# Second products of a fused attention and two-layer MLP kernel as seven per step from pair four on, their weights prepared during pairs one to three

**Profile.** The page is one execution under the profiler, slowest core; times in us unless marked ns, Lnnn a source line. Parts: engine busy times, 40 slices in busy tenths (PEclk is TensorE's granted clock), DMA queues, the critical chain, the costliest instruction groups (busy, mean ns, idle before and its releaser), DMA issues.

```text
span 1498.4 us, 20608 instructions
## 1 busy us (share of the span) xinstructions
PE 1464.3 (98%) x7002; PEld 1222.7 (82%) x7002; DVE 807.6 (54%) x1308; ACT 539.8 (36%) x964; POOL 654.2 (44%) x519
## 2 busy tenths in 40 slices
PE   7798999999999999999999999999999999999999
PEld 7677778888788888888888888888888888888898
DVE  5556576856867547664464444534533633533444
ACT  4545354534434324332242223444322322322222
POOL 5677655748524234331331242888722313312211
PEclk9999999999999999999999999999999999999999
DMA  8998586765867766746655563486775585475595
GB/s 271 335 348 284 179 301 218 275 239 199 305 210 238 237 204 194 226 131 194 220 180 177 180 207 126 158 327 245 261 254 174 159 280 178 134 246 177 169 329 190
DMA packets 150630, 335.68 MB, mean 224 GB/s; under 512 B 12800, under 2 KB 30208, under 8 KB 142848
## 3 DMA queue, kind: packets, MB, share of 16 engines
q1 hardware_dynamic: 144432, 323.08, 64.3%
q10 hardware_dynamic: 6096, 11.28, 2.3%
HBM read 259.08 MB, written 75.24 MB: 223 GB/s over the span
## 4 chain that ended last, share of the span: by engine, by line
PE 86%; DVE 5%; ACT 3%; issue 3%; DMA 2%; POOL 2%; ACTq 0%; DVEq 0%; POOLq 0%
PE round L1649 13%; PE round L1652 13%; PE round L1651 13%; PE y_bank L1677 8%; PE y_bank L1679 8%; PE y_bank L1678 8%; PE third_bank L1649 5%; PE third_bank L1652 5%; PE third_bank L1651 5%; PE att_bank L1582 2%; ACT xops L1188 1%; PE round L1539 1%; PE round L1540 1%; PE round L1541 1%; DMA q_sb<-q 1%
## 5 line engine op out<-in xcount | busy, mean ns | idle before, releaser
L656 POOL TENSOR_TENSOR h<-hid,h 128x512 fp32r<-128x512 f32 (+1 forms) x156 | 200.7, 1288 | 517.0 <-ACT h L1145 516.9
L1649 PE MATMUL round<-xops,wring 128*128 128x512 f32 (+1 forms) x930 | 356.5, 383 | 3.2 <-DVE c L1377 2.8
L1652 PE MATMUL round<-xops,wring 128*128 128x512 f32 (+1 forms) x930 | 352.9, 379 | 0.0
L1651 PE MATMUL round<-xops,wring 128*128 128x512 f32 (+1 forms) x930 | 352.6, 379 | 0.0
L1442 DVE TENSOR_TENSOR y_sb<-y_sb,y_bank 128x512 f32<-128x512 f32 x232 | 158.5, 684 | 227.6 <-PE y_bank L1679 227.1
L1649 PEld LDWEIGHTS round<-xops,wring 128*128 128x128 f32 x930 | 174.9, 188 | 37.5 <-DVE c L1377 3.2
L1652 PEld LDWEIGHTS round<-xops,wring 128*128 128x128 f32 x930 | 174.9, 188 | 33.4
L1651 PEld LDWEIGHTS round<-xops,wring 128*128 128x128 f32 x930 | 175.0, 188 | 31.7
L1145 ACT ACTIVATE h<-hid 128x512 fp32r<-128x512 f32 (+1 forms) x156 | 95.4, 612 | 203.2 <-DVE hid L1403 125.0
L1677 PE MATMUL y_bank<-h,wout 128*128 128x512 f32 x384 | 151.8, 395 | 0.0
L1679 PE MATMUL y_bank<-h,wout 128*128 128x512 f32 x384 | 149.8, 390 | 0.0
(11 more groups left out here) (198 smaller groups left out, 2549.3 us busy)
## 6 DMA issues: line engine op xcount, KB each, us to landing
wring<-kept SPq DMA_DIRECT2D x216, 512.0 KB, 4.0
wout<-kept_o SPq DMA_DIRECT2D x36, 1024.0 KB, 6.2
wring<-kept SPq DMA_DIRECT2D x108, 256.0 KB, 3.3
stage<-x_dram SPq DMA_DIRECT2D x32, 512.0 KB, 5.9
kept<-wring SPq DMA_DIRECT2D x9, 1792.0 KB, 9.5
kept<-wring SPq DMA_DIRECT2D x12, 1024.0 KB, 6.3
raw<-w_g SPq DMA_DIRECT2D x21, 512.0 KB, 5.6
x_dram<-y_sb SPq DMA_DIRECT2D x36, 256.0 KB, 4.2
```

The lines of the kernel that those rows point to most:

```text
L656: pool.tensor_tensor(h[:, t, 1, 0:cols], hid[:, t, 0:cols], h[:, t, 0, 0:cols].bitcast(F32), ALU.subtract).then_inc(h_lo_ready, 1)
L1649: pe.matmul(dst[:, 0:g.cols], hi, x1, start=(i in (1, 5) and c == 0), stop=False, skip_group_check=True)
L1651: pe.matmul(dst[:, 0:g.cols], hi, x2, start=False, stop=False, skip_group_check=True)
L1652: mm = pe.matmul(dst[:, 0:g.cols], lo, x1, start=False, stop=(c == 1), skip_group_check=True)
```

**Starting point.**

| what | value |
|---|---|
| median of 3 runs | 1503.43 us (1500.14 to 1506.07) |
| profiled execution | 1500.6 us, its span 1498.4 us |
| granted TensorE clock, mean | 0.998 |
| PE busy | 1464.3 us (98%), 7002 instructions |
| weight loads (PEld) | 1222.7 us (82%) |
| VectorE (DVE) | 807.6 us (54%) |
| ScalarE (ACT) | 539.8 us (36%) |
| GpSimd (POOL) | 654.2 us (44%) |
| DMA | 335.68 MB, mean 224 GB/s |
| share of the chain of waits that ended last | PE 86%, DVE 5%, ACT 3% |

**Reference program.**

```python
# q, k, v: (8, 8, 576, 64)
q_s = softmax(q, axis=-1); k_s = softmax(k, axis=2)
kv = einsum('bhsd,bhse->bhde', k_s, v)
x = einsum('bhsd,bhde->bhse', q_s, kv).transpose(0, 2, 1, 3).reshape(4608, 512)
# layer one: w_gate, w_val (512, 1536), w_out (1536, 512)
g = x @ w_gate
x = (g * sigmoid(g) * (x @ w_val)) @ w_out
# layer two: w1, w2, w3 (512, 768), w_out (768, 512)
h = maximum(maximum(x @ w1, x @ w2), x @ w3)
out = h @ w_out
```

**Modification.** From pair four of layer one on (`FAST_FROM = 3`), the second product of a step is computed as seven products per half of the output as well: 14 units of three matmuls instead of eight of six (in the last pair, instead of four of six with 512 columns; the new ones have 256). VectorE makes four sums of hidden tiles per step (`sum_h`), ScalarE and GpSimd round and split seven operands instead of four tiles (`round_h`, `rest_h`), ScalarE copies two partial results between PSUM banks (`seed_y`), and VectorE takes 12 results per step (`add_y`) instead of eight. Three PSUM banks serve the units, and layer two alternates between two hidden buffers. The combined w_out of both layers, and the combined w1, w2, w3 of layer two, are prepared in 18 portions, one per step of the second to fourth pair (pairs one to three in the program's numbering), on GpSimd and ScalarE, and kept in HBM (`prepare_*`); pair five makes no weights any more, and its groups load theirs from HBM. The operands of w_out come in four loads per step of 1.75 MB together, instead of one of 1 MB. Some splits of x at the turn of a pair move from GpSimd to VectorE. The output is written transposed, as (128, 4, tokens), and the host puts it in order.

```diff
+POOL_X = (0, 2, 4)
+VECTOR_X = (1, 3, 5, 6)
+W_OP = {1: 0, 5: 1, 2: 2, 6: 3, 3: 4, 7: 5, 4: 6}
+OF_TWO = {0: slice(0, 3, 2), 1: slice(1, 6, 4), 2: slice(3, 7, 3)}
...
+FAST_FROM = 3
+Y_SEVEN = (1, 5, 2, 6, 3, 7, 4)
+H_MADE = [(0, 2, 6, 1, 3, 4, 5), (0, 2, 1, 3, 4, 6, 5)]
+H_PRODUCT = {0: 1, 1: 5, 2: 2, 3: 6, 4: 3, 5: 7, 6: 4}
+H_TILE = {0: 0, 1: 2, 3: 6}
+H_AT_ONCE = [(2, 3, 7), (2, 3)]
+H_READY = {0: 1, 2: 2, 6: 3}
+H_SUMMED = {1: 1, 3: 2, 5: 3, 4: 4}
+Y_PLACE = {2: 0, 6: 2, 3: 2, 5: 6, 7: 6, 4: 4}
...
-        of_step = 8 if layer == 1 or COLS[pair] == BLOCK else 4
+        of_step = 14 if pair >= FAST_FROM else 8
         for s in range(count):
             for kind in range(kinds):
                 groups.append(Group(pair, len(steps), s, kind, layer, s == 0 and kind == 0,
                                     s == count - 1 and kind == kinds - 1, COLS[pair]))
-            steps.append(Step(pair, s, layer, of_step, units, s == count - 1, COLS[pair]))
+            steps.append(Step(pair, s, layer, of_step, units, takes, s == count - 1, COLS[pair]))
             units += of_step
+            takes += 12 if of_step == 14 else 8
...
+PREPARED = ([(1, n) for n in range(F1 // 2)] + [(0, n) for n in range(3 * F2 // 2)]
+            + [(2, n) for n in range(F2 // 2)])
+PREPARE = [OF_TWO[0], OF_TWO[1], OF_TWO[2], slice(4, 5)]
+PREPARE_LOAD, PREPARE_SUM, PREPARE_AT = 0.14, 0.48, [0.50, 0.56, 0.80, 0.94]
...
+AFTER_STEP = [
+    (1, ("sum_h", 1)), (1, ("sum_h", 3)), (2, ("sum_h", 5)), (2, ("sum_h", 4)),
+    (3, ("split_h", 1)), (4, ("split_h", 3)), (5, ("split_h", 4)), (5, ("split_h", 6)), (6, ("split_h", 5)),
+]
+AFTER_STEP_2 = [
+    (1, ("sum_h", 1)), (1, ("sum_h", 3)), (2, ("sum_h", 5)), (2, ("sum_h", 4)),
+    (2, ("split_h", 1)), (3, ("split_h", 3)), (4, ("split_h", 4)), (5, ("split_h", 5)),
+]
+AFTER_LAST = {1: [3], 3: [4], 5: [5]}
+FIRST_SLOT = 7
+LATE_SLOTS = (4, 5, 6, 8, 9, 10, 12, 13, 14, 15, 18, 20, 21, 22)
+BESIDE = ("sum_h", "split_h", "prepare_load", "prepare_sum", "prepare", "prepare_keep")
...
+def y_slot(s, k):
+    step = STEPS[s]
+    if s == LAST_STEP:
+        return 4 + (17 * k + 13) // 14
+    if step.layer == 1:
+        return 4 + k
+    if step.number == 0:
+        return FIRST_SLOT + k
+    return LATE_SLOTS[k] if step.final else 4 + k
...
+def y_units(s):
+    if s == LAST_STEP:
+        return [(j, i) for i in Y_SEVEN for j in range(2)]
+    return [(j, i) for j in range(2) for i in Y_SEVEN]
...
+        if s and fast(s - 1):
+            slots = 7 * kinds
+            at = {slot: [y] for slot, y in enumerate(carried)}
+            carried = []
+            for slot, (what, o) in AFTER_STEP if slow(s - 1) else AFTER_STEP_2:
+                at.setdefault(slot, []).append((what, s - 1, o))
+            for k, y in enumerate(ys):
+                slot = y_slot(s, k)
+                if slot < slots:
+                    at.setdefault(slot, []).append(y)
+                else:
+                    carried.append(y)
+            for kind in range(kinds):
+                n = group_of(s, kind)
+                done = [("product", n, 1), ("product", n - 1, 4)] + [("product", n, i) for i in SEVEN[1:-1]]
+                for slot, e in enumerate(done):
+                    units.append(e)
+                    units += at.get(7 * kind + slot, [])
+            continue
...
+    units += [("sum_h", LAST_STEP, o) for o in (1, 3, 5, 4)] + [("split_h", LAST_STEP, 1)]
+    for k in range(STEPS[-1].units):
+        units.append(("y", LAST_STEP, k))
+        units += [("split_h", LAST_STEP, o) for o in AFTER_LAST.get(k, [])]
...
+        if 0 < pair < PAIRS1:
+            for t in range(F1 // 2):
+                u = (pair - 1) * (F1 // 2) + t
+                begin = where["product", group_of(pair * F1 // 2 + t, 0), 1]
+                share = (where["product", group_of(pair * F1 // 2 + t, 1), 1] - begin) * 2
+                timed += [(begin + PREPARE_LOAD * share, ("prepare_load", u)),
+                          (begin + PREPARE_SUM * share, ("prepare_sum", u))]
+                for k, place in enumerate(PREPARE_AT):
+                    timed += [(begin + place * share, ("prepare", u, k)),
+                              (begin + (place + 0.06) * share, ("prepare_keep", u, k))]
...
+        w_ops = wout[:, :, :, :].rearrange("p a b t -> p (a b t)")[:, 0:7 * 512]\
+            .rearrange("p (o h e) -> p o h e", o=7, h=2)
+        v_flat = v_sb[:, :, :, :].rearrange("p a t e -> p (a t e)")
+        h_sum = [kt_sb[:, 0:BLOCK], v_flat[:, 0:BLOCK]]
...
+        def h_source(s, o):
+            hid = hid_of(s)
+            return (hid[:, 0, :], h_sum[0], hid[:, 1, :], h_sum[1], hid[:, 1, :], hid[:, 2, :], hid[:, 3, :])[o]
...
+        def hid_read(s, t):
+            if not fast(s):
+                return [(h_lo_ready, 4 * s + ORDER[t] + 1)]
+            q = s - FIRST_FAST
+            return {0: [(h_op_lo, 7 * q + h_rank(s, 0) + 1), (h_sums, 4 * q + 3)],
+                    1: [(h_op_lo, 7 * q + h_rank(s, 4) + 1)],
+                    2: [(h_op_lo, 7 * q + h_rank(s, 5) + 1)],
+                    3: [(h_op_lo, 7 * q + h_rank(s, 6) + 1), (h_sums, 4 * q + 1)]}[t]
+        def hid_free(s, t):
+            if STEPS[s].layer == 1 or STEPS[s - 1].layer == 1:
+                return hid_read(s - 1, t)
+            if STEPS[s - 2].layer == 1:
+                return [(prepare_lo, 4 * len(PREPARED)), (prepare_kept[1], 32 * len(PREPARED))]
+            return hid_read(s - 2, t)
...
+        def y_bank(s, j, i):
+            if s == LAST_STEP and j:
+                return {1: att_banks[1], 2: att_banks[1], 5: a_bank(NGROUPS - 1), 3: a_bank(NGROUPS - 1)}\
+                    .get(i, rounds[2 * NGROUPS % 3])
+            return {1: y_banks[0], 2: y_banks[0], 5: att_banks[0], 3: att_banks[0]}.get(i, y_banks[1])
...
+            def prepare_rest(u, k):
+                to = prepare_slots(k)
+                pool.wait_ge(prepare_hi, 4 * u + k + 1)
+                pool.tensor_tensor(to[:, :, 1, :], prepare_from(k), to[:, :, 0, :].bitcast(F32),
+                                   ALU.subtract).then_inc(prepare_lo, 1)
+            def rest_h(s, o):
+                cols = STEPS[s].cols
+                pool.wait_ge(h_op_hi, 7 * (s - FIRST_FAST) + h_rank(s, o) + 1)
+                pool.tensor_tensor(h_op(o, 1)[:, 0:cols], h_source(s, o)[:, 0:cols],
+                                   h_op(o, 0)[:, 0:cols].bitcast(F32), ALU.subtract).then_inc(h_op_lo, 1)
...
+            def prepare_keep(u, k):
+                kind, number = PREPARED[u]
+                sp.wait_ge(prepare_lo, 4 * u + k + 1)
+                to = (kept2, kept_y1, kept_y2)[kind][number, :, PREPARE[k], :, :]
+                sp.dma_start(to, prepare_slots(k).bitcast(F32)).then_inc(prepare_kept[k % 2], 16)
...
+            def load_w_ops(s, piece):
+                slots = piece_slots(piece)
+                layer, number = STEPS[s].layer, STEPS[s].number
+                for buffer, count in prepared(layer, number):
+                    sp.wait_ge(prepare_kept[buffer], count)
+                sp.wait_ge(y_done, w_op_free(s, piece))
+                kept = kept_y1 if layer == 1 else kept_y2
+                sp.dma_start(w_ops[:, slots, :, :].bitcast(F32), kept[number, :, slots, :, :])\
+                  .then_inc(w_op_in[piece], 16)
...
-                    at = FIRST_TOKEN[pair] + unit * P
-                    sp.dma_start(out[at:at + P, :], y_sb[:, unit, :]).then_inc(y_stored[unit], 16)
+                sp.wait_ge(y_taken, taken)
+                t, m = divmod(unit, 4)
+                at = FIRST_TOKEN[pair] + t * cols
+                to = x2_dram if STEPS[s].layer == 1 else out
+                sp.dma_start(to[:, m, at:at + cols], y_sb[:, unit, 0:cols]).then_inc(y_stored[unit], 16)
...
+            def round_h(s, o):
+                cols, q, rank = STEPS[s].cols, s - FIRST_FAST, h_rank(s, o)
+                if o in H_READY:
+                    act.wait_ge(h_ready, 4 * s + H_READY[o])
+                else:
+                    act.wait_ge(h_sums, 4 * q + H_SUMMED[o])
+                act.wait_ge(y_done, h_op_free(s, o))
+                if q == 0 and o in (3, 4, 5):
+                    act.wait_ge(item_done, NITEMS * BATCH)
+                act.activation(h_op(o, 0)[:, 0:cols], h_source(s, o)[:, 0:cols], ACT.Copy).then_inc(h_op_hi, 1)
+            def seed_y(s, j):
+                cols = STEPS[s].cols
+                act.wait_ge(y_done, y_number(s, j, 1))
+                if s == LAST_STEP and j:
+                    act.wait_ge(*taken(NGROUPS - 2, 2))
+                elif j:
+                    act.wait_ge(y_taken, y_take(s, 0, 4))
+                else:
+                    act.wait_ge(y_taken, y_take(s - 1, 1, 4) if s > FIRST_FAST else STEPS[s].takes)
+                act.activation(y_bank(s, j, 6)[:, 0:cols], y_bank(s, j, 1)[:, 0:cols], ACT.Copy)\
+                   .then_inc(y_seeded, 1)
...
+            def sum_h(s, o):
```

(136 more changed lines are left out.)

395 lines of the change are left out of this document (224 added, 171 removed).

**Estimate beforehand.** TensorE was taken to bound the kernel wherever the change acts. Of 25 us of matmuls saved, 6 us for layer-one waits and 2 us at the end came off: 17, rounded up to 18, giving 1485 us, range 1477 to 1498.

**After the run.** The kernel needs nearly the same time, 0.32% more.

| | before | after |
|---|---|---|
| median | 1502.88 us (18 runs, 1499.88 to 1506.07) | 1508.01 us (18 runs, 1502.59 to 1510.95) |
| ratio after to before, 95% interval | | 1.0032 (1.0024 to 1.0040): slower by 0.3% |
| profiled execution, its span | 1500.6, 1498.4 us | 1503.7, 1501.9 us |
| granted TensorE clock, mean | 0.998 | 0.993 |
| DMA moved | 335.68 MB | 388.44 MB |

What follows compares the result with a forecast made beforehand.

Steps and rivals of the forecast that it cites:

- The case named as the strongest on the other side: Units wait throughout, 1.5 us at each of 21 steps, or weights arrive late: 1510 us; slower had chance 0.08.
- the prepared weights: Pairs two to four: preparation adds DMA and GpSimd work, expected to fit with DMA at 0.62.
- each matmul removed counts in full: Wherever the change acts, TensorE is the bound, so each 512-column matmul taken away saves 0.225 us.
- what goes at 25 us: 18 full steps behind the third pair lose 108 matmuls, 24.3 us; the last pair's three steps, about 1 us more.
- that step of the sum by which only 8 us would not be hidden: Layer-one steps and the end: exposed waits of 6 us and 2 us, taken off the 25 us saved.
- 1 us for each of six layer-one steps: One hidden buffer waits for seven splits of 1.31 us, and units wait for takes: 6 us together.
- 2 us at the end: At the end, seven splits at 0.73 us are partly exposed, costing 2 us.
- the forecast 70: Layer-one steps: VectorE rises from 53% to about 70% busy, leaving room on average.
- 50 was forecast: Layer-one steps: GpSimd rises from 37% to 50% busy, with three more splits (3.9 us) per step.
- 0.69 was forecast: Per step on VectorE, four additions, priced like takes, and four more takes cost 5.5 us together.

**Why the prediction was wrong.**

**The sign was wrong.** The forecast was 1485 us (1477 to 1498) with a chance of 0.84 for faster; the kernel takes 1508.0 us for 1502.9, 0.3% slower. The case named as the strongest on the other side, 1510 us by waits throughout, is near what happened, but not by its mechanism: the prepared weights were hardly a problem (some 1 us in pairs two and three), and the waits were bunched at a few places.

**The main cause.** TensorE lost about 30 us while it was spared 26 us of matmuls. Most of the loss lies in what the change put on GpSimd and VectorE around it, at four places where the kernel has no slack: the steps of pair four, layer one, and the first step of layer two (14 us, less 8 us saved: with the new products left out of pair four alone the kernel took 1501.8 us), the opening (3.7 us: with only the first pair's splits of x back on the old engines it took 1504.3 us), the turns of the later pairs, and the last pair. TensorE's waits from pair four on add up to 15.4 us in the profiled execution, against 0.4 before. Beside them stand matmuls that became dearer in every step (6 us) and stretches of half clock behind the longer waits.

**Right: each matmul removed counts in full.** The forecast took TensorE as the limit wherever the change acts and priced what goes at 25 us. The matmuls that went, at 0.2267 us each (0.12 for 256 columns), are 25.7 us. In the middle of a layer-two pair a step went from 39.44 to 38.42 us, 1.02 less for six matmuls fewer (1.36 us); the other 0.34 went into the dearer matmuls told below.

**Wrong: that step of the sum by which only 8 us would not be hidden** (1 us for each of six layer-one steps, 2 us at the end). Measured against the same terms: 14 us in pairs four and five, for the layer-one steps and the turn behind them (6 forecast), 7.1 in the last pair (2 forecast), 6.3 in pairs six to eight and 2.3 or more in the opening, for which the sum had nothing. It was worked out from average loads: VectorE rises from 53% (700 to 800 us before) to 67% (800 to 900 us after), near the forecast 70, and GpSimd from 37% to 70%, where 50 was forecast since the preparation had no term; that still looks like room. But each engine takes its work in order, and what matters is the longest chain between two events that TensorE waits for. In the first step of pair five that chain is: sums on VectorE (two of the four at 1.0 to 1.2 us in the mean, where 0.69 was forecast), roundings on ScalarE, splits of 1.3 us on GpSimd, and only then may the next hidden tile be written into the same buffer. It ended at 961.1 us and TensorE stood still for 3.0 us. With the other of the two buffers used there the kernel took 1504.0 us. With all splits of the hidden operands cut to 16 columns it took 1498.1 us, so 10 us hang on these splits in all, on the chain and on what they do to VectorE beside them; the run does not divide the two.

**Missed: the change reached the opening.** The new division of the splits of x holds for every pair, so one more split of 2.4 us stood on GpSimd at 129 us. VectorE's operation on 96x8 elements beside it lasted 4.32 us instead of 0.36, and TensorE waited 3.4 us instead of 1.0. The diff showed the division and the forecast passed over it. The Trainium skill, page "SBUF — State Buffer", section "SBUF: two separate sides", says that GpSimd and some VectorE operations share one pair of ports, which whichever starts first holds for its whole instruction while the other blocks. The trace agrees that VectorE is held up, but it was held over the ends of four GpSimd instructions in a row and came free with the fifth, at 135.6 us, while GpSimd worked on. Why with that one is open.

**Missed: a matmul became dearer.** Units that read their hidden operand from the old attention buffers set off stretches in which matmuls start 0.232 us apart instead of 0.2267. A step of 126 matmuls takes 28.89 us, not 126 x 0.2267 = 28.56; over 18 full steps this is 6 us. When the buffers of two operands were exchanged the stretches moved with them. When all these buffers were laid 41 KB lower nothing changed; that shift keeps their alignment to 8 KB, so alignment as the cause was not tested. Why reading them costs this is open.

**Missed: the clock.** Where TensorE had waited 3.0 us it then ran at 1.2 GHz for 3.4 us (mean granted clock 0.57 from 964 to 968 us), which costs another 1.7 us. The profiled executions show 0.998 before and 0.993 after. The Trainium skill, page "TensorE: Matmul & The Clock Gate", section "Part 1: The HAM clock gate", has the clock gated to half where the engine has been idle; the trace agrees for this wait. A wait of 2.2 us in the first step of pair nine stands in seven traces of the changed kernel and its variants: half clock followed in three and full clock in four. In the last step, behind a wait of 1.8 us, the kernel after ran at a mean granted clock of 0.74 from 1492.2 us to its last matmul:

```profile
1492.20:1498.70 6.50, 5.99 (x35) 5.81 (x36) 5.23 (x13) 0.80 (x3) 2.50 (x4) 0.74 0.22 73
```

That step took 30.5 us in the three traces with this dip and 29.3 in the four where the clock stayed full. In the opening, too, five of six traces have a dip (130 to 150 us) that the profiled execution of the kernel after lacks. So this part varies between executions, and it is likely much of why the total does (1502.6 to 1510.9 us after); no run shows the clock of an execution by stretch and its time together often enough to say how much.

**Not settled.** The turns of pairs six to eight lose about 1.2 us each to takes and splits of x in VectorE's queue (waits of 0.5 and 0.35 us), and pair nine loses 7 us, of which the trace names a wait of 2.2 us for a split of x, one of 1.8 us for a hidden split in the last step, and the half clock behind it. No run took VectorE's share away, so how much of this is its queue was only read from the trace. The other order of hidden buffers, the first pair's splits of x on the old engines and the buffers laid lower gave 4.1 us together (1503.9 us), not the 8.0 of their single results.

**What to carry to other kernels.**

When a full TensorE is given less to do, the saving is certain and small, and the price is set by the tightest chain beside it: for each buffer that the new work reads, follow the chain of in-order engines up to the instruction that may overwrite it, above all where a stage has only one such buffer, at turns of a loop and at the end. Averages of 67 or 70% busy say nothing of that. And read a diff for constants that hold for the whole program: a new division of work between two engines acts also where the gain is not.

**What the runs showed of the hardware that had not been expected.**

- A VectorE operation on 96x8 elements in SBUF took 4.32 us beside a GpSimd that worked without a pause from 129.2 us past the end of it at 135.6, and up to 5.52 us in other traces with the same order of work; it took 0.36 us in the kernel before, where GpSimd also worked without a pause (from 129.4 us on) but in another order.
- Matmul starts of 512 columns were 0.2267 us apart for hundreds in a row, and 0.232 for 9 to 27 in a row from each unit that read its moving operand from certain buffers; laying these 41 KB lower changed nothing.
- Behind the same 2.2 us wait of TensorE in the same instruction the granted clock over the next 4 us was 0.57 in one trace (new products from pair five on) and 1.00 in another (the kernel after):

```profile
1425.00:1429.00 4.00, 4.00 (x20) 3.71 (x19) 1.61 (x2) 1.43 (x3) 4.00 (x4) 0.57 0.68 224
```

```profile
1427.00:1431.00 4.00, 4.00 (x28) 3.74 (x29) 2.08 (x4) 2.07 (x5) 4.00 (x4) 1.00 0.78 263
```
